# Attention with two feed-forward layers on one core: first units split early, products with v reordered, v of the first block made on GpSimd

**Trace summary.** How to read it: one execution, slowest core, us unless ns; L and a number is a source line. 1 busy time by engine, 2 the same in 40 slices (tenths; PEclk the granted TensorE clock), 3 DMA queues, 4 the chain that set the end, 5 groups by cost and what they waited for, 6 DMA issues and landing times.

```text
span 1099.2 us, 18390 instructions
## 1 busy us (share of the span) xinstructions
PE 1081.9 (98%) x5920; PEld 960.0 (87%) x5920; DVE 719.1 (65%) x1757; ACT 778.6 (71%) x1370; POOL 674.3 (61%) x831
## 2 busy tenths in 40 slices
PE   7998999999999999999999999999999999999998
PEld 6888999999888888888888888888888888899998
DVE  6986778877576877683758676755666766433422
ACT  6997797978677878684858786866676766455543
POOL 4667677777566567665565666664655554466564
PEclk9999999999999999999999999999999999999999
DMA  4224443554534444435333344343433222344442
GB/s 152 68 63 136 138 133 111 153 153 134 152 105 119 112 117 120 129 107 148 111 109 121 110 113 118 114 142 112 117 110 104 81 80 74 111 136 126 127 128 88
DMA packets 76848, 128.62 MB, mean 117 GB/s; under 512 B 8656, under 2 KB 26064, under 8 KB 76752
## 3 DMA queue, kind: packets, MB, share of 16 engines
q1 hardware_dynamic: 76464, 127.24, 39.9%
q10 hardware_dynamic: 288, 0.20, 0.1%
HBM read 122.68 MB, written 4.72 MB: 116 GB/s over the span
## 4 chain that ended last, share of the span: by engine, by line
PE 92%; DVE 4%; ACT 2%; issue 1%; POOL 1%; DMA 0%; SPq 0%; ACTq 0%; DVEq 0%; POOLq 0%
PE bank L838 23%; PE bank L840 23%; PE bank L839 23%; PE scores L803 7%; PE turned L815 5%; PE pv L832 3%; PE pv L833 3%; PE bank L882 2%; PE turned L813 1%; DVE top L628 1%; DVE prob L643 1%; PE pv L830 1%; DMA k_raw<-k_in 0%; PE bank L803 0%; PE pv L827 0%
## 5 line engine op out<-in xcount | busy, mean ns | idle before, releaser
L416 POOL TENSOR_TENSOR w_lo<-w_raw,w_hi 128x512 fp32r<-128x512 f32 x320 | 413.2, 1295 | 188.3 <-ACT w_hi L498 183.6
L838 PE MATMUL bank<-x_hi,w_hi 128*128 128x512 f32 (+1 forms) x640 | 239.4, 374 | 1.5 <-DVE g_lo L704 0.6
L838 PE MATMUL bank<-g_hi,w_hi 128*128 128x512 f32 (+1 forms) x640 | 238.2, 372 | 0.1
L498 ACT ACTIVATE w_hi<-w_raw 128x512 fp32r<-128x512 f32 x320 | 199.7, 625 | 53.2 <-PE bank L840 53.1
L840 PE MATMUL bank<-x_hi,w_lo 128*128 128x512 f32 (+1 forms) x640 | 236.0, 369 | 0.0
L839 PE MATMUL bank<-x_lo,w_hi 128*128 128x512 f32 (+1 forms) x640 | 235.9, 369 | 0.0
L840 PE MATMUL bank<-g_hi,w_lo 128*128 128x512 f32 (+1 forms) x640 | 235.9, 369 | 0.0
L839 PE MATMUL bank<-g_lo,w_hi 128*128 128x512 f32 (+1 forms) x640 | 235.6, 368 | 0.0
L628 DVE TENSOR_REDUCE top<-scores 128x1 f32<-128x576 f32 x132 | 99.9, 757 | 107.2 <-PE scores L803 106.0
L520 ACT ACTIVATE p_hi<-turned 128x640 fp32r<-128x640 f32 x144 | 101.7, 706 | 74.6 <-PE turned L815 72.5
L504 ACT ACTIVATE prob<-scores,edge 128x576 f32<-128x576 f32 x132 | 97.8, 741 | 66.5 <-DVE edge L636 65.5
(11 more groups left out here) (74 smaller groups left out, 1736.1 us busy)
## 6 DMA issues: line engine op xcount, KB each, us to landing
w_raw<-weights SPq DMA_DIRECT2D x320, 256.0 KB, 2.7
k_raw<-k_in SPq DMA_DIRECT2D x64, 288.0 KB, 2.8
v_raw<-v_in SPq DMA_DIRECT2D x64, 160.0 KB, 2.2
yT<-y_out SPq DMA_DIRECT2D x12, 256.0 KB, 3.2
q_raw<-q_in SPq DMA_DIRECT2D x15, 192.0 KB, 2.9
q_raw<-q_in SPq DMA_DIRECT2D x16, 160.0 KB, 2.9
q_raw<-q_in SPq DMA_DIRECT2D x16, 128.0 KB, 2.8
q_raw<-q_in SPq DMA_DIRECT2D x16, 96.0 KB, 2.7
```

What stands on the lines that cost most here:

```text
L416: nc.gpsimd.tensor_tensor(w_lo[:, slot], w_raw[:, slot], f32(w_hi[:, slot]), ALU.subtract).then_inc(w_lo_ready, 1)
L498: nc.scalar.activation(w_hi[:, slot], w_raw[:, slot], ACT.Copy).then_inc(w_hi_ready, 1)
L838: nc.tensor.matmul(out, w_hi[:, slot, i], moving_hi, start=first, stop=False)
```

**Old kernel.**

| what | value |
|---|---|
| median of 3 runs | 1100.78 us (1100.62 to 1100.8) |
| profiled execution: time, span | 1101.04 us, 1099.2 us |
| PE busy | 1081.9 us, 98% |
| PEld, DVE, ACT, POOL busy | 960.0, 719.1, 778.6, 674.3 us |
| chain that ended last, by engine | PE 92%; DVE 4%; ACT 2%; issue 1%; POOL 1% |
| granted TensorE clock, mean | 1.0 |

**Task.**

```python
def _attn_ref(q, k, v, tau):                      # q, k, v: (4, 8, 576, 64) f32
    scale = 1.0 / np.sqrt(q.shape[-1])
    scores = scale * np.matmul(q, k.transpose(0, 1, 3, 2))
    thresh = np.max(scores, axis=-1, keepdims=True) - tau
    scores = np.where(scores >= thresh, scores, -1000000000.0)
    scores = scores - np.max(scores, axis=-1, keepdims=True)
    attn = np.exp(scores)
    attn = attn / (np.sum(attn, axis=-1, keepdims=True) + 1e-09)
    return np.matmul(attn, v).astype(np.float32)
...
    x = attn_out.transpose(0, 2, 1, 3).reshape(B * S, H * D)     # (2304, 512)
    h = x @ w_in                                                 # (512, 2048)
    x = (h * np.clip(h + 3.0, 0.0, 6.0) / 6.0) @ w_out           # (2048, 512)
    r = np.maximum(x @ w2_in, 0.0)
    return (r * r) @ w2_out
```

**Patch.** Three things differ. The first three units of weights are split in tick 22 in place of 23, on ScalarE ahead of `normalise` and `upper_x`, on GpSimd behind `lead_x` and `empty_rows`; `unit_start` runs in ticks 23, 25 and 28 in place of 25, 26 and 28, and the multiplications of constants end with tick 22 in place of 24 (tick 24 had none). The product with v takes all multiplications with the high part of the probabilities first and waits for the low part only behind them. In the first block GpSimd makes the high part of v, which ScalarE made, as well as the low one. The order of the operations inside a tick is changed on ScalarE, VectorE and GpSimd. `FIRST_UNITS` is used by nothing.

```diff
@@ -68,6 +68,7 @@
     return [t for t, tile in enumerate(TILES) if tile.job == job and tile.x in (x, None)]
 
 
+HEAD_V = sum(JOBS[h // 2].block == 0 for h in range(HEADS))
 FIRST_TILE = [tiles_of(h // 2, h % 2)[0] for h in range(HEADS)]
 FINAL_TILE = [tiles_of(h // 2, h % 2)[-1] for h in range(HEADS)]
 
@@ -76,7 +77,8 @@
 HEAD_TILES = sum(JOBS[tile.job].block == 0 for tile in TILES)
 LEAD = HEAD_TILES + 5
 TICKS = LEAD + len(BLOCKS) * SLOTS + 1
-START_TICKS = [HEAD_TILES + ahead for ahead in (1, 2, 4)]
+FIRST_UNITS = [5 + 2 * unit for unit in range(3)]
+START_TICKS = [HEAD_TILES + ahead for ahead in (-1, 1, 4)]
 BUSY_SLOTS = 58
 
 
@@ -249,6 +251,7 @@
         q_hi_ready = sem("q_hi_ready")
         k_hi_ready = sem("k_hi_ready")
         v_hi_ready = sem("v_hi_ready")
+        lead_v_hi = sem("lead_v_hi")
         q_lo_ready = sem("q_lo_ready")
         k_lo_ready = sem("k_lo_ready")
         first_lo = sem("first_lo")
@@ -404,9 +407,20 @@
                                         ALU.subtract).then_inc(q_lo_ready, 1)
                 pool.wait_ge(q_lo_ready, h)
 
+            def lead_v(h):
+                x = h % 2
+                if h >= 2:
+                    pool.wait_ge(pv_ready, h - 1)
+                pool.wait_ge(v_loaded[x], 16 * (h // 2) + 16)
+                nc.gpsimd.tensor_copy(v_st[:, x, :, v_hi_at[x]], v_raw[x][:]).then_inc(lead_v_hi, 1)
+
             def lower_v(h):
                 x = h % 2
-                pool.wait_ge(v_hi_ready, h + 1)
+                if JOBS[h // 2].block == 0:
+                    lead_v(h)
+                    pool.wait_ge(lead_v_hi, h + 1)
+                else:
+                    pool.wait_ge(v_hi_ready, h + 1 - HEAD_V)
                 nc.gpsimd.tensor_tensor(v_st[:, x, :, v_lo_at[x]], v_raw[x][:], f32(v_st[:, x, :, v_hi_at[x]]),
                                         ALU.subtract).then_inc(v_lo_ready, 1)
 
@@ -443,16 +457,16 @@
                     for t in MASK_AT[tick]:
                         if t < HEAD_TILES:
                             lead_sum(t)
+                    for chunk in CHUNK_AT[tick]:
+                        if chunk < PAIRS - 1:
+                            lead_x(chunk)
                     for p in MASK_AT[tick]:
                         empty_rows(p)
-                    if tick == LEAD - 6:
+                    if tick == LEAD - 7:
                         for unit in range(3):
                             lower_unit(unit)
                     for h in SPLIT_QK_AT[tick]:
                         lower_qk(h)
-                    for chunk in CHUNK_AT[tick]:
-                        if chunk < PAIRS - 1:
-                            lead_x(chunk)
                     for h in SPLIT_V_AT[tick]:
                         lower_v(h)
                 else:
@@ -563,25 +577,26 @@
 
             for tick in range(TICKS):
                 if tick < LEAD:
-                    if tick == LEAD - 6:
-                        for unit in range(3):
-                            upper_unit(unit)
                     for h in CORR_AT[tick]:
                         correction(h)
                     for t in UPPER_AT[tick]:
                         upper_prob(t)
                     for t in EXP_AT[tick]:
                         exponent(t)
-                    for h in SPLIT_V_AT[tick]:
-                        upper_v(h)
                     for h in SPLIT_Q_AT[tick]:
                         upper_q(h)
+                    for h in SPLIT_V_AT[tick]:
+                        if JOBS[h // 2].block > 0:
+                            upper_v(h)
+                    if tick == LEAD - 7:
+                        for unit in range(3):
+                            upper_unit(unit)
+                    for t in NORM_AT[tick]:
+                        normalise(t)
+                    for chunk in CHUNK_AT[tick]:
+                        upper_x(chunk)
                     for h in SPLIT_K_AT[tick]:
                         upper_k(h)
-                    for chunk in CHUNK_AT[tick]:
-                        upper_x(chunk)
-                    for t in NORM_AT[tick]:
-                        normalise(t)
                 else:
                     before = slot_of(tick - 1)
                     if before and before[2] == 1 and before[3] > FC and before[3] % 2:
@@ -603,14 +618,15 @@
                     if now and now[0] + 3 < len(BLOCKS) * SLOTS:
                         upper_unit(now[0] + 3)
                     for h in SPLIT_V_AT[tick]:
-                        upper_v(h)
+                        if JOBS[h // 2].block > 0:
+                            upper_v(h)
                     before = slot_of(tick - 1)
                     if before and before[3] < FC:
                         upper_g(before[0], before[1], before[3])
+                    for t in UPPER_AT[tick]:
+                        upper_prob(t)
                     for h in SPLIT_Q_AT[tick]:
                         upper_q(h)
-                    for t in UPPER_AT[tick]:
-                        upper_prob(t)
 
         @block.vector
         def _(dve):
@@ -746,11 +762,11 @@
                         add_halves(h)
                     for t in SHARE_AT[tick]:
                         share(t)
+                    for t in LOWER_AT[tick]:
+                        lower_prob(t)
                     for chunk in CHUNK_AT[tick]:
                         if chunk >= PAIRS - 1:
                             lower_x(chunk)
-                    for t in LOWER_AT[tick]:
-                        lower_prob(t)
                     for t in MASK_AT[tick]:
                         mask(t)
                 else:
@@ -818,18 +834,20 @@
             def times_v(h):
                 job, x = JOBS[h // 2], h % 2
                 size = slice(0, job.length)
-                pe.wait_ge(p_lo_ready, FINAL_TILE[h] + 1)
+                pe.wait_ge(p_hi_ready, FINAL_TILE[h] + 1)
                 pe.wait_ge(v_lo_ready, h + 1)
                 if h:
                     pe.wait_ge(x_raw_ready, h)
+                for j in range(FULL):
+                    nc.tensor.matmul(pv[:, size], v_st[:, x, j], p_hi[:, x, j + 1, size], start=(j == 0), stop=False)
                 if job.block == 0:
-                    for part in (p_hi, p_lo):
-                        nc.tensor.matmul(pv[:, size], v_st[0:REM, x, FULL], part[0:REM, x, 0, size],
-                                         start=(part is p_hi), stop=False)
-                else:
-                    nc.tensor.matmul(pv[:, size], v_st[:, x, FULL], p_hi[:, x, 0, size], start=True, stop=False)
+                    nc.tensor.matmul(pv[:, size], v_st[0:REM, x, FULL], p_hi[0:REM, x, 0, size], start=False, stop=False)
+                pe.wait_ge(p_lo_ready, FINAL_TILE[h] + 1)
+                if job.block == 0:
+                    nc.tensor.matmul(pv[:, size], v_st[0:REM, x, FULL], p_lo[0:REM, x, 0, size], start=False, stop=False)
+                else:
+                    nc.tensor.matmul(pv[:, size], v_st[:, x, FULL], p_hi[:, x, 0, size], start=False, stop=False)
                 for j in range(FULL):
-                    nc.tensor.matmul(pv[:, size], v_st[:, x, j], p_hi[:, x, j + 1, size], start=False, stop=False)
                     last = nc.tensor.matmul(pv[:, size], v_st[:, x, j], p_lo[:, x, j + 1, size], start=False,
                                             stop=(j == FULL - 1))
                 last.then_inc(pv_ready, 1)
@@ -887,15 +905,15 @@
                         score_tile(t)
                     for t in TURN_AT[tick]:
                         turn(t)
-                    if 0 < tick < START_TICKS[0] and not VALUE_AT[tick]:
-                        keep_busy(5)
                     for g in range(EARLY):
                         if tick == START_TICKS[g]:
                             unit_start(g)
+                    if 0 < tick < START_TICKS[0] and not VALUE_AT[tick]:
+                        keep_busy(5)
+                    if 0 < tick < START_TICKS[0] and not VALUE_AT[tick]:
+                        keep_busy(3)
                     for h in VALUE_AT[tick]:
                         times_v(h)
-                    if 0 < tick < START_TICKS[0] and not VALUE_AT[tick]:
-                        keep_busy(3)
                 else:
                     for t in SCORE_AT[tick]:
                         score_tile(t)
```

**Estimate beforehand.** The prediction took TensorE to bound the kernel nearly everywhere (busy 1081.9 of 1099.2 us). A lead restarting 1.5 us later plus a few tenths for the last tile made about +1.7 us: 1102.4 us, range 1098.0 to 1104.8.

**After the run.** The edit hardly moved the run time (+0.46%).

The changed kernel takes 1105.75 us (median of 5 runs, 1104.92 to 1106.24) against 1100.64 before: ratio 1.0046, 95% interval 1.0035 to 1.0058. It is slower by 5.1 us. The profiled execution took 1105.56 us, its span is 1103.8, 4.6 more than before.

The account below looks back on a forecast made before the run.

Parts of the forecast that it names:

- a change within 0.2%: Whole kernel: time nearly unchanged, chance 0.46, against 0.34 for slower and 0.2 for faster.
- relief for ScalarE in the lead and the new order of the products with v buy next to nothing: Nearly whole kernel: TensorE is the bound and the products with v are as many as before, so next to no gain.
- the weights come late, by the order on ScalarE and GpSimd: Close of the lead, tick 22: x_hi at 78.7, first w_lo at 81.4 us; TensorE stands still until then.
- the pause costs only its own length, at a full clock: Close of the lead: TensorE's wait for the first w_lo enters the sum without any term for a slower clock.
- the strongest rival: Close of the lead: pause of over 4 us lowers the granted clock, time 1104.5 us; no chance of its own given.
- a pair of products that took 0.82 us: Kernel before, after the first wait: 0.82 us against 0.43 later, taken as showing that a pause can lower the clock.
- delays of the last tile add a few tenths: Close of the lead: last tile's share and turning, behind three w_lo on GpSimd, add a few tenths of a us.
- the late restart: Close of the lead: the lead restarts 1.5 us later in net, the unit_start pulled forward (about 1.75) being saved later.
- the v work moved to GpSimd needs no term: First block, GpSimd's high part of v: the prediction does not mention it and gives it no size.

**Why the direction was right and the size wrong.**

The main cause of the loss is the early split of the first units. With it alone undone the kernel takes 1101.29 us, against 1105.75 with it and 1100.73 before, so it holds 4.5 us. It moved TensorE's first work on the weights to a tick in which w_lo, the low parts of the weights that GpSimd makes, weren't ready, and took away the multiplications of constants that kept TensorE busy there. TensorE stood still for 4.13 us, the granted clock fell to half in that time, and the work behind the pause ran slow for 5 us. The prediction had 1102.4 us, slower than before, but gave its largest chance, 0.46, to a change within 0.2%.

The close of the lead is the stretch from its last score tile to the first one behind it. The steps of the prediction, one by one:

- **That relief for ScalarE in the lead and the new order of the products with v buy next to nothing: right, as far as the traces show.** Behind the lead the span is 1008.17 us before and 1007.81 after. In the lead the first product starts 0.6 us earlier, but that is a transfer that landed earlier in this execution.
- **That the weights come late, by the order on ScalarE and GpSimd: right in its mechanism.** It had ScalarE make the weights' high parts ahead of x_hi, the high part of the attention's output, GpSimd wait for x_hi and make x_lo, its low part, and only then w_lo. With one w_lo put ahead of x_lo on GpSimd the pause was 1.67 us in place of 4.13 and the kernel took 1102.77 us. That the times agree nearly to the tenth (x_hi at 78.7 us and the first w_lo at 81.4 predicted; 78.71, and 81.55 for TensorE's start, measured) is in part luck: ScalarE came to the weights 0.4 us later than taken, since the lead ran later by then, and its operations overlap, so that the chain to x_hi took 2.7 us and not 3.1.
- **That the pause costs only its own length, at a full clock: the step that failed.** The sum of the prediction has no term for the clock; its fall was the strongest rival, at 1104.5 us. In each window from 80 to 86 us the granted clock is 0.50. With TensorE kept busy through the same pause the clock stays at 1.00 in the close of the lead and the kernel takes 1103.92 us, so the slow clock costs 1.8 us (2.0 by the traces of the close, 19.95 and 17.96). The prediction's price for it, 2.1 us, was about right; it was left out of the sum. The row that it read the risk from, a pair of products that took 0.82 us at the start of the kernel before and 0.43 later, does not settle the clock: the table by windows prints 1.00 there, but the first entry of the clock in that trace begins only at 10.3 us. The Trainium skill, TensorE: Matmul & The Clock Gate, section "What's actually happening", says that the throttled state is the default and that activity releases it; the trace agrees, with 0.50 while TensorE stood still and 1.00 again from between 86 and 87 us, after 5 us of products.
- **That delays of the last tile add a few tenths: mis-sized.** With the clock held, the close of the lead takes 17.96 us against 15.38 before, +2.6, where the prediction had +1.7: 1.5 for the late restart and a few tenths for the last tile. Work resumes 1.2 us later (5.5 us behind the last score tile, 4.3 before). The other 1.3 come from the last tile: before, one unit_start stood between its turning and its product with v and covered the splitting of its probabilities. Moved ahead of that turning it covers nothing: the product with v begins 1.39 us after the last four transposes begin (90.78 to 92.17), 0.79 of it a wait for p_hi, their high part, where before the next work began 0.36 us after them (85.15 to 85.51); and the wait for p_lo, the low part, ahead of the turning is 0.41 us with the clock held, 0.17 before. With the early split undone, and with it the places of unit_start, the wait for p_hi is gone and the close takes 15.36 us; with the units split in ticks 5, 7 and 9 but unit_start left early, the 0.79 us are there.
- **That the v work moved to GpSimd needs no term: missed.** In the traces the way to the last score tile is 1.0 us longer: two more operations of 0.45 us, with their gaps, stand between two den (the sums for normalising) on GpSimd, and VectorE waits for the second ahead of a p_lo that TensorE needs. TensorE's wait for it is 1.21 us, 0.18 before. In the time it isn't settled: the kernel with the early split undone is 0.56 us over before, and the interval of the ratio, 0.9997 to 1.0015, holds 1.

The terms by the traces: the start 0.6 earlier, the way to the last score tile +1.0, the late weights and the last tile +2.6, the slow clock +2.0 (19.95 - 17.96), the rest -0.4; together the 4.6 us of the spans. The medians differ by 5.1; without the early landing of the transfer, which isn't of the change, the terms give 5.2.

That splitting the weights in tick 22 held the close up was tried the other way round: with the first units split in ticks 5, 7 and 9 and all else as changed, the pause is 0.36 us, the close of the lead takes 13.89 us, and the kernel takes 1100.01 us. The early start did save 1.5 us of the close there (15.38 before), but 1.1 is lost on the way to the last score tile (69.74 us against 68.64), where the wait for p_lo is still 1.21 us, and against before no difference in time is shown.

Not tried: the new order of the products with v by itself, and GpSimd's high part of v by itself. So the cost of the v work is read from the waits, and no run takes it away.

**What to carry to other kernels.**

To start an engine's work earlier, follow each operand back through the programs of the engines that make it, and see what stands ahead of it there: here the weights were loaded and their high parts done, but GpSimd's program had put a wait for x_hi ahead of their low parts. Filler work on TensorE can look like waste: whoever takes it away should show that the gap is filled, for here a pause of 4.13 us cost its length and 1.8 us more of slow work behind it. A small operation put into a helper engine's program delays all that stands behind it, and on the engine that waits for it, all that stands behind the wait; where a wait is taken away, look first for the one that it hid.

**What was not expected of the hardware.**

The length of a pause alone did not tell whether the granted clock falls. It fell from full to half within the pause of 4.13 us (between 79 and 80 us, TensorE having stopped at about 77.4). It stayed full over pauses of 1.67 us (one w_lo put ahead of x_lo) and 1.03 us (before). But in the kernel with TensorE kept busy through the pause it fell at 98.2 us, just after a wait of 1.43 us, with TensorE at work again, and stayed at half until 101.7, while the kernel before came through the same wait of 1.43 us at 1.00. After the fall in the long pause it took 5 us of products, from 81.55 to between 86 and 87 us, until the clock was full again. Products of 384 columns that follow each other in 0.17 us at full clock (88.94 to 89.11) followed in 0.32 (82.04 to 82.36) at half.
